# When the sync queue loads the keys and queries of a recurrence: four loads ahead of the block writes, one chunk early

## What was changed

In the loop over chunks on the sync queue, the second half of the keys and both halves of the queries of chunk c + 4 are asked for directly behind the first half of the keys, ahead of the block writes of chunk c + 3. Before, they stood behind these and behind the write of the inverse. The padding loads of c = 1 stay where they were. The last three turns are not touched.

```diff
             for c in range(1, NC - 3):
                 if c + 4 < NC:
                     load_k(c + 4, 0)
+                    load_q(c + 4, 0)
+                    load_k(c + 4, 1)
+                    load_q(c + 4, 1)
                 blocks_written(c + 3, 0, NU)
                 inverse_written(c + 2)
                 if c == 2:
                     sp.wait_ge(cleared, 2)
                 front_rows(c - 2)
                 if c == 1:
                     load_padding()
-                if c + 4 < NC:
-                    load_k(c + 4, 1)
-                if c + 4 < NC:
-                    load_q(c + 4, 0)
                 blocks_out(c + 3)
-                if c + 4 < NC:
-                    load_q(c + 4, 1)
                 blocks_in(c + 2)
```

## What the kernel has to compute

```python
def _attn_ref(q, k, v, beta):
    k_n = k / (np.linalg.norm(k, axis=-1, keepdims=True) + 1e-06)
    ...
    for t in range(S):
        ...
        y[:, :, t] = np.einsum('bhd,bhde->bhe', q[:, :, t], state)
        v_old = np.einsum('bhde,bhd->bhe', state, kt)
        state = state + bt[:, :, :, None] * np.einsum('bhd,bhe->bhde', kt, vt - v_old)

def reference(**kwargs):
    ...
    x = attn_out.transpose(0, 2, 1, 3).reshape(B * S, H * D)
    x = _moe_ref(x=x, **moe_kwargs)
    return _moe2_ref(x=x, **moe2_kwargs)
```

## The kernel as it stood

| | |
|---|---|
| time, median of 3 (range) | 1410.93 us (1408.49 to 1415.09) |
| profiled execution: time, span | 1411.33 us, 1409.5 us |
| granted TensorE clock, mean | 0.977 |
| busy: PE, DVE, ACT, POOL | 1319.1 (94%), 1006.2 (71%), 349.7 (25%), 407.6 (29%) us |
| chain of waits, share: PE, DVE, issue, DMA, SPq | 81%, 9%, 4%, 2%, 1% |
| recurrence (chunks) | about the first 310 us of the span |

### Its profile

One profiled execution on the slowest core, in us unless ns is written; L12 is line 12 of the kernel. 1 busy time (PEld: TensorE's weight loads), 2 busy tenths in 40 slices (PEclk: granted clock), 3 DMA queues, 4 the chain that ended last, 5 costly groups with the idle time before them and its releaser, 6 DMA issues.

```text
span 1409.5 us, 33261 instructions
## 1 busy us (share of the span) xinstructions
PE 1319.1 (94%) x12201; PEld 1204.1 (85%) x12202; DVE 1006.2 (71%) x1882; ACT 349.7 (25%) x849; POOL 407.6 (29%) x564
## 2 busy tenths in 40 slices
PE   7777878789999999999999999999999999999996
PEld 7766777678999999987999999999999999999996
DVE  5766767656666666678777777777777777777775
ACT  4555555440111110132111111211111111211111
POOL 2112222115444440565212121313131313121325
PEclk8998999989999999999999999999999999999999
DMA  8745454436243222100000000000000000000003
GB/s 183 145 96 128 111 118 95 123 131 200 73 153 107 78 103 69 41 12 12 23 12 22 11 22 11 23 11 23 11 22 11 22 11 16 18 14 20 11 17 117
DMA packets 101963, 85.49 MB, mean 61 GB/s; under 512 B 57520, under 2 KB 93488, under 8 KB 101872
## 3 DMA queue, kind: packets, MB, share of 16 engines
q1 hardware_dynamic: 77520, 44.57, 13.1%
q10 hardware_dynamic: 21280, 29.94, 7.0%
q0 software_dynamic: 3072, 9.71, 1.9%
HBM read 68.01 MB, written 16.18 MB: 60 GB/s over the span
## 4 chain that ended last, share of the span: by engine, by line
PE 81%; DVE 9%; issue 4%; DMA 2%; POOL 1%; ACT 1%; SPq 1%; ACTq 0%; POOLq 0%; DVEq 0%
PE bank L1304 23%; PE bank L1306 23%; PE bank L1305 23%; PE bank L883 7%; PE bank L1340 2%; POOL out_dram L877 1%; DVE terms L1868 1%; SPq L509 1%; DVE inverse L1871 1%; PE bank L1311 1%; DVE terms L1887 1%; DMA kq_sb<-in_kq_dram 1%; DVE sums L2249 1%; PE bank L1053 1%; DVE X L1910 1%
## 5 line engine op out<-in xcount | busy, mean ns | idle before, releaser
L2264 DVE SCALAR_TENSOR_TENSOR y_all<-bank,aux_all,y_all 128x384 f32<-128x384 f32 x360 | 218.1, 616 | 102.2 <-PE bank L1306 100.0
L2249 DVE TENSOR_TENSOR sums<-bank,sums 128x512 f32<-128x512 f32 x336 | 223.8, 689 | 58.7 <-PE bank L1306 45.7
L1763 ACT ACTIVATE gTh<-sums 128x512 fp32r<-128x512 f32 x192 | 110.9, 625 | 614.4 <-PE bank L1306 610.6
L1304 PE MATMUL bank<-v2h,gTh 128*128 128x384 f32 x768 | 257.4, 335 | 1.4 <-DVE y_all L2264 0.7
L1306 PE MATMUL bank<-v2h,gTl 128*128 128x384 f32 x768 | 257.3, 335 | 0.0
L1305 PE MATMUL bank<-v2l,gTh 128*128 128x384 f32 x768 | 257.0, 335 | 0.0
L715 POOL TENSOR_TENSOR w_split_sb<-w_raw,w_split_sb 128x384 fp32r<-128x384 f32 (+1 forms) x98 | 110.3, 1169 | 155.3 <-ACT w_split_sb L1717 143.3
L1304 PEld LDWEIGHTS bank<-v2h,gTh 128*128 128x128 f32 x768 | 144.2, 188 | 3.9 <-DVE y_all L2264 1.0
L1305 PEld LDWEIGHTS bank<-v2l,gTh 128*128 128x128 f32 x768 | 144.2, 188 | 1.8
L1306 PEld LDWEIGHTS bank<-v2h,gTl 128*128 128x128 f32 x768 | 144.1, 188 | 0.0
L2253 DVE SCALAR_TENSOR_TENSOR gTl<-sums,gTh 128x512 fp32r<-128x512 f32 x192 | 139.5, 768 | 4.9 <-ACT gTh L1763 1.6
(11 more groups left out here) (250 smaller groups left out, 2680.0 us busy)
## 6 DMA issues: line engine op xcount, KB each, us to landing
w_raw<-in_moe_w_dram ACTq DMA_DIRECT2D x13, 1536.0 KB, 7.0
xs_in<-x_rows SPq DMA_DIRECT2D x31, 203.0 KB, 2.5
v_raw<-in_moe_w_dram SPq DMA_DIRECT2D x15, 384.0 KB, 3.2
kq_sb<-in_kq_dram SPq DMA_DIRECT2D x28, 192.0 KB, 4.1
vt_sb<-in_vt_dram ACTq DMA_DIRECT2D x20, 192.0 KB
vA_raw<-in_moe_w_dram SPq DMA_DIRECT2D x15, 256.0 KB, 2.6
kq_sb<-in_kq_dram SPq DMA_DIRECT2D x14, 256.0 KB, 5.0
x_rows<-zeros SPq DMA_DIRECT2D x15, 203.0 KB, 2.8
```

The lines of the kernel that those rows point to most:

```text
L1304: pe.matmul(dst, lh, rh, start=first, stop=False)
L1763: act.activation(sum_place(gTh, k), sums[:, SUM_TILE[k]], ACT.Relu).then_inc(g_hi, 1)
L2249: dve.tensor_tensor(out_, x, y, ALU.add).then_inc(sum_ok, 1)
L2264: dve.scalar_tensor_tensor(out=a, in0=src, scalar=share, in1=a, op0=ALU.mult, op1=ALU.add).then_inc(acc_ok, 1)
```

## On the chip

Change in run time: -0.88%.

The changed kernel takes 1399.05 us (median of 4 runs, 1397.86 to 1400.42), the kernel before beside it 1411.34 us: a ratio of 0.9912, 95% interval 0.9886 to 0.9937, 12.3 us faster. On another chip, with more runs, the ratio was 0.9932 (0.9907 to 0.9957). The forecast was 1394 us, with a range of 1389 to 1405: the time lies in the range, and 5 us above the forecast.

What follows compares the result with a forecast made beforehand. TensorE was taken to pace the recurrence, pausing for each chunk's last load. Seven pauses of 2.66 us make 18.6 us, less some tenths about 17: 1410.9 - 17 = 1394 us, range 1389 to 1405.

Steps and rivals of the forecast that it cites:

- The cause: Recurrence, start of each chunk on TensorE: the pause is the last query load landing; earlier issue removes it, about 17 us.
- The shorter run of issues: Sync queue, block writes to block reads: three issues (1.3 us) fewer, shortening a path forecast as not last now.
- The reading of the pauses: TensorE before key and query products: "issue" pause read as last load landing, issued 133.27 us, TensorE on 5.6 us later.
- The idle stretch: Sync queue before block writes: 10.5 us idle, three more issues of some 0.43 us fit, loads land over 10 us early.
- the sum: TensorE pauses in the recurrence: five total 13.3 us, 2.66 each; seven chunks give 18.6 us, about 17 us expected.
- some tenths: Recurrence: VectorE or the block path may take back this much elsewhere, besides first-turn padding loads; 18.6 becomes about 17 us.
- The rival for the missing part: Follow-up theory C, ScalarE in the recurrence: its order is the next limit; scaling values earlier gives 8 to 12 us less.

## Looking back

### Why the forecast had the cause right and its size too large

**The cause.** TensorE used to stand still at the start of each of seven turns because the last load of a chunk's keys and queries landed late, behind the sync queue's block writes. With all four loads issued in the queue's idle stretch these pauses fell from 21.9 us to 0.2 us. That the landing made them is shown by the trace of the kernel before and by two runs. In the trace TensorE goes on 0.09 us after the landing of that load, in all seven turns. With only the last quarter of the queries late again, behind the block reads where it delays no block transfer, seven pauses of 3.1 to 6.8 us came back, each ending 0.09 us after the landing, and the kernel took 1432.1 us, slower than the 1409.8 us of the kernel before beside it. With the loads early but three small transfers put into their old places, so that the way from the first block write to the last block read took longer than before (13.6 against 12.7 us a turn), it took 1402.6 us. The shorter run of issues is thus not the source of the gain; up to some 3 us of it may be.

**The reading of the pauses.** The forecast took a pause that the chain of waits calls "issue" for the landing of a load, since TensorE went on 5.6 us after the last issue. That held. The 5.6 us was not a constant, though: issued last and behind the block reads, with no other load of its kind just ahead of it, the same load let TensorE go on after 3.3 us.

**The idle stretch.** The forecast said that four loads fit between the block reads and the next block writes, and land more than 10 us before TensorE needs them. They were all issued by 110.1 us, the writes began at 120.9 us, when ScalarE let them, and in six of the seven turns the loads landed 9.6 to 16.2 us ahead. In the first turn a padding load, left in its place, landed last, as the forecast had allowed for; it cost the 0.2 us.

**The step that was off: the sum, in two places that partly cancel.** The forecast put the pauses at 18.6 us, seven times the mean of five pieces of the chain of waits. They came to 21.9 us: a piece of the chain can be shorter than the pause that it belongs to (3.32 of 4.51 us), and the longest pause, 5.70 us, was not among the five. Against that it took off "some tenths" here and there, 1.6 us in all, for the padding loads, VectorE and the block path, and nothing for TensorE's own program. What came was 12.3 us, so 9.6 us were lost on the way. The pauses were 3.3 us larger than forecast and the losses 8.0 us larger; that only 4.7 us of error are left in the gain (17 against 12.3 us) is in part luck.

The largest loss in the trace is on TensorE itself, 10.9 us: pauses in the middle of groups of products, at fixed places of its program a multiple of about 126 matmul records apart, grew from 4.5 to 15.4 us. Two things show that they are waits for the program's next instructions. With eight warming products added near 27 us, they stayed at the same record counts, which is 16 records earlier in the source. And each of them ends 1.2 to 1.7 us after a 16,384-byte packet of the instruction queue has ended.

The rest of the account, by the two profiles: waits on two of VectorE's results, the error of the recurrence (`err`) and the masked products (`PT`), rose by 3.2 us, the wait on a third (`X`) fell by 1.5 us, and TensorE's busy time fell by 4.0 us, the granted clock of the recurrence being 0.94 instead of 0.92. With the pauses that makes 21.7 - 10.9 - 3.2 + 1.5 + 4.0 = 13.1 us, against 12.0 by the profiled spans.

The Trainium skill, "Runtime: NRT & Kernel Launch", section "Instruction fetch mechanics", says that an engine's instructions are fetched in 16 KiB blocks of 256, and that crossing a block is mostly hidden. The trace agrees with the block: 126 matmuls and as many weight loads make 252 records, and each of the 63 packets of the instruction queue has 16,384 bytes. What was not hidden came to 4.5 us of the recurrence before the change, and to 15.4 us after it.

**Why these pauses grew.** The packets' times give most of an answer. Count the time from TensorE's entry into a block of 126 records to the end of the packet that brings the next block. With loads of keys and queries in flight it is 3.3 us on average in the kernel before and 3.5 in the changed one; with none in flight it is 2.2 and 2.5. So the loads go with a later packet in both kernels. But TensorE went through the blocks with loads in flight in 7.2 us on average before, since six of these 11 blocks held an old pause, in which it stood still for these very loads, and in 4.0 us after. The late packet was covered by the old pause, and is not covered now. In the six profiles of kernels with early loads 83 to 99% of the time of these pauses is lost in the 12 to 15 of 29 blocks with loads in flight (12.8 of 15.4 us in the changed kernel). An example is the block that ends with the pause of 3.01 us: its packet ended 6.0 us after TensorE had entered it, with four loads in flight, and 2.0 us after in the kernel before, with none. That it is the loads' traffic which delays the packets rests on this coincidence in time; it is not shown, since no run changed the traffic alone.

Three kernels with late loads fit this: their pauses on the grid come to 4.5 us (before), 4.3 (the last quarter late) and 7.4 (the kernel before with half of the values scaled earlier), against 11.5 to 18.0 us in six profiles of kernels with early loads. Two profiled runs of the changed kernel itself differ by 3.3 us in time (1399.3 and 1396.0) and by 3.4 us in these pauses (15.4 and 12.0); across different kernels the time does not follow their sum so closely (one profile with values scaled earlier has 16.1 us of them at 1390.6 us).

**The rival for the missing part.** After the change ScalarE works without a gap from the 32-wide product to the first part of the next products, so its order looked like the next limit. Scaling half of the values earlier took TensorE's waits on `err` and `PT` down by 4.2 us, but on one chip brought 4.5 us (1399.4 to 1395.0) with overlapping intervals, not the 8 or more that it would bring as the limit, while the pauses in the program rose from 12.0 to 18.0 us. Without the change it brought nothing that can be measured (1408.8 against 1409.8 us). Shifting the program alone gave as much (1394.1 us), so the few microseconds are not shown to be ScalarE's.

### What to carry to other kernels

A pause that the profile puts down to nothing ("issue") should be placed twice: by the turn of the loop, and by the count of instructions behind it. If it recurs once a turn ahead of the same group, look for a load that lands then, and move its issue into idle time of its queue. If it recurs every so many instructions inside groups without a wait, compare it with the packets of the instruction queue: it may be the program's own supply, and idle time won elsewhere may be lost there. Sum a gain from whole pauses and from all of them, and expect only a part of it where the engine would have to issue without a rest: here 12.3 of 21.9 us.

### What the runs showed of the hardware that was not expected

- TensorE paused up to 3.8 us inside a group of short products, at places a multiple of about 126 matmul records apart. The places moved with the program when 16 records were added ahead of them, and all 94 such pauses ended 1.2 to 1.7 us after a packet of the instruction queue.
- The same 192 KB load let TensorE go on 4.9 to 6.0 us after its issue with two other quarters issued in the 1.5 us ahead of it, and 3.0 to 3.5 us after when it was issued alone, behind the block reads. Block reads issued behind it are not what makes the difference: in the changed kernel none are, and with three quarters issued ahead of it the load landed 5.6 to 6.9 us after its issue.

The instruction queue's row of the changed kernel's page (queue, kind, packets, MB, share of 16 engines):

```profile
q8 instruction: 63, 1.03, 0.3%
```
